# A delta-rule scan that feeds a feed-forward product: chunk 0's results written straight into x, tile 1's x fetched in two halves, and blank products in TensorE's early pauses

## The chip, the cores and the metric
One core of one Trainium2 chip. The metric is the device time of one execution in microseconds (us), median of several runs; lower is better.

## The reference
Three stages on 3072 tokens (4 batches of 768), 384 channels (8 heads of 48). The scan:

```python
for t in range(S):
    kt, vt, bt = (k_n[:, :, t], v[:, :, t], beta[:, :, t, None])
    y[:, :, t] = np.einsum('bhd,bhde->bhe', q[:, :, t], state)
    v_old = np.einsum('bhde,bhd->bhe', state, kt)
    state = state + bt[:, :, :, None] * np.einsum('bhd,bhe->bhde', kt, vt - v_old)
...
x = y.transpose(0, 2, 1, 3).reshape(B * S, H * D)       # 3072 x 384
r = np.maximum(x @ w_in, 0.0)                           # w_in 384 x 2048
x = (r * r) @ w_out
h = np.maximum(np.maximum(x @ w1, x @ w2), x @ w3)      # 384 x 768 each
out = h @ w_out2
```

## The kernel before
The scan is done in 12 chunks of 64 tokens; two chunks make one round, and one tile of 512 columns of x over all batches. For each round VectorE inverts 32x32 triangles, TensorE merges them (X, T), and for each chunk come the products Q (queries with keys), R and V (values), Y (the results) and S (the state). Each chunk's Y is split into a high and a low part, stored to scratch in DRAM and loaded again as x with channels on the partitions. The feed-forward products H (x times w_in, nine matmuls) and P (times w_out, nine matmuls) of tile t run interleaved with the chain of round t+1, in the order of one list, `plan`, that every engine's program follows. Tile 0 is worked in two halves of 256 columns, so that H of chunk 0 can begin before chunk 1 is done: H 0 to 15 need chunk 0, H 16 to 31 need chunk 1, and H 32 needs all of tile 1. Blank products (128x128 of zeros) are made by `keep_busy`.

Of the kernel before, what the change touches and what calls it, by code (L numbers as in the profile page):

```python
# [18 lines left out]
def build(nc, k_t, q_t, k_tc, q_tc, k_tok, v_tok, beta_blk, w_in, w_out, w1, w2, w3, w_out2, mask_in, out):  # L19
# [18 lines left out]
    with ExitStack() as ctx:  # L38
# [70 lines left out]

        QF = W_PARTS = 4  # L110
# [41 lines left out]
        y_p, yh_set, yl_set, st_y = sem("y_p"), sem("yh_set"), sem("yl_set"), sem("st_y")  # L152
        st_y0_hi = [sem("st_first_y_hi_g0"), sem("st_first_y_hi_g1")]
        st_y0_lo = [sem("st_first_y_lo_g0"), sem("st_first_y_lo_g1")]
        ld_x0, ld_x = [sem("ld_x0_first"), sem("ld_x0_second")], [sem(f"ld_x_{k}") for k in range(KM)]
# [56 lines left out]
        def chain(r):  # L212
            more = r + 1 < NR
            if r:
                out = [("X", r), ("T", r)]
                out += [("K", 2 * r + 2), ("K", 2 * r + 3)] if more else []
                if r == 1:
                    out[1], out[2] = out[2], out[1]
                for s in (2 * r, 2 * r + 1):
                    out += [("R", s), ("V", s), ("Q", s)] if s % 2 == 0 else [("Q", s), ("R", s), ("V", s)]  # L220
                    out += [("Y", s), ("S", s)]
                return out[:-8] + [("root", r + 1)] * more + out[-8:]
            return [("X", 0), ("lo", 0), ("lo", 1), ("lo", 2), ("T", 0), ("V", 0), ("root", 1), ("Y", 0), ("S", 0)]

        def chain_end():
            return [("Q", 1), ("R", 1), ("V", 1), ("Y", 1), ("S", 1)]
# [23 lines left out]
        EARLY, SWITCH = 0, 19  # L250
        plan = [("K", 0), ("K", 1), ("root", 0), ("norm", 0), ("K", 2), ("Q", 0), ("K", 3)] + chain(0)
        plan += [("part", f) for f in range(EARLY)] + [("x", 0)]
        for t in range(NR):
            steps = feed(t)
            if t == 0:
                first, rest = steps[:SWITCH], steps[SWITCH:]
                steps = merged(first, chain_end(), 2, 17) + merged(rest, chain(1), 0, len(rest) - 9) + [("x", 1)]
                for f in range(EARLY, NF):
                    steps.insert(steps.index(("H", f - EARLY)) + 1, ("part", f))
            elif t + 1 < NR:  # L260
                steps = merged(steps, chain(t + 1), 4 if t == 1 else 2, 27) + [("x", t + 1)]
# [18 lines left out]
        for point in ("X", "T", "V", "Y"):  # L280
            BANKS[point, 0] = (0, 1)
        BANKS["Q", 0] = BANKS["S", 0] = (2, 3)
# [25 lines left out]
        def vector_order():  # L308
# [5 lines left out]
            def fill(until):  # L314
                nonlocal ve
                while todo and free.get(todo[0][:3], 0) <= ve and ve + todo[0][3] <= until:
                    ve += todo[0][3]
                    out.append(todo.pop(0)[:3])
# [7 lines left out]
            for w in plan:  # L326
# [13 lines left out]
                if w == ("x", 0):  # L340
                    pe, opening = max(pe, 70.5), False
# [7 lines left out]
                if what in on_ve:  # L349
                    if what in us:  # L350
                        fill(pe - (0.0 if opening else 1.0))
                    ve = max(ve, pe) + on_ve[what]
                    if w not in (("R", 0), ("Q", 0), ("T", 0)):
# [12 lines left out]
        def emptied(what, n, half):  # L366
# [4 lines left out]
                    "S": [(s_set, 2 * n + half + 1)], "Y": [(yl_set, 2 * n + half + 1)]}[what]  # L371

        @block.sync
        def _(sp):
# [45 lines left out]
            def y_store(s):  # L420
                at = s // 2 * TT_ + s % 2 * NG * P
                for g in range(NG):
                    for src, dst, done, first in ((y_hi, yh_v, yh_set, st_y0_hi), (y_lo, yl_v, yl_set, st_y0_lo))[:2 if s else 1]:
                        sp.wait_ge(done, 2 * s + g + 1)
# [6 lines left out]
            def x_first(j):  # L431
# [52 lines left out]
            for what, i in plan:  # L484
# [5 lines left out]
                elif what == "Q" and 0 < i and i + 1 < NS:  # L490
                    q2_load(i + 1)
                elif what == "R" and i + 1 < NS:
# [5 lines left out]
                elif what == "Y":  # L498
                    if i > 1 and i + 2 < NS:
                        qb_load(i + 2)  # L500
                    y_store(i)
                    if i < 2:
                        x_first(i)
                    if i == 0:
                        sp.wait_ge(ld_x0[0], 64)
                    if i == 1:
                        qb_load(2)
                        qb_load(3)
                elif what == "x" and i:
                    x_load(i)  # L510
# [66 lines left out]
        def _(ae):  # L577
# [42 lines left out]
            def y_stored(s):  # L620

                if 1 <= s <= 2:
                    for g in range(NG):
                        ae.wait_ge(st_y0_hi[g], N_ST // 4 * s)
                elif s:
# [68 lines left out]
            for what, i in plan:  # L694
                if what == "root":
                    root(i)
                    if i == 0:
# [10 lines left out]
                elif what == "V":  # L708
                    values(i)
                elif what == "Y":  # L710
                    result_high(i)
                elif what == "S" and i == 0:
                    low_first()
# [56 lines left out]
        def _(ve):  # L770
# [200 lines left out]

            def result_low(s):
                if 1 <= s <= 2:
                    for g in range(NG):
                        ve.wait_ge(st_y0_lo[g], N_ST // 4 * s)
                elif s:
                    ve.wait_ge(st_y, N_ST * (s - 2))
                for g in range(NG):
                    ve.wait_ge(yh_set, 2 * s + g + 1)
# [14 lines left out]
            for what, i, m in ve_plan:  # L994
# [18 lines left out]
                elif what == "S":  # L1013
                    state(i)
                elif what == "Y":
# [37 lines left out]
        def _(pe):  # L1053
# [142 lines left out]

            def result(s):
# [4 lines left out]
                if s:  # L1202
                    pe.wait_ge(s_set, 2 * s)
                    for p in range(NP):
                        for g in range(NG):
                            for x in range(2):
                                rows = side(x, 0, D)
                                mm(banks[g][side(x, g, D), CK * p:CK * p + CK], st[rows, g, p, :],
                                   qb[rows, s % 2, g, p, :], p == 0, False)

                def point(p, g, x):
                    rows = side(x)
                    return mm(banks[g][side(x, g, D), CK * p:CK * p + CK], vr[rows, g, p, :], mt[rows, g, p, :],
                              s == 0 and p == 0, p == NP - 1)
# [3 lines left out]
            def hidden(i):  # L1218
                t, f = tile_of(i), i % NF
                if i < 2:  # L1220
                    free_bank(((("S", 0), 1), (("K", 2), 0))[i])
                else:
                    pe.wait_ge(relu_set, i - 1)
                if i == 0:
                    pe.wait_ge(w_lo_set, W_PARTS * KM)
                if i < N0 and f == 0:
                    pe.wait_ge(ld_x0[i // NF], 64)
                cols, tok = slice(P * f, P * f + P), cols_of(i)
                for k in range(KM):
                    if f == 0 and t:  # L1230
                        pe.wait_ge(ld_x[k], 32 * t)
# [20 lines left out]
            def keep_busy(count):  # L1252

                for _ in range(count):
                    mm(att[0][:, 0:P], blank[:, :], blank[:, :])
# [4 lines left out]
            for what, i in plan:  # L1260
                if what == "X" and i == 0:
                    free_banks("X", 0)
                    pe.wait_ge(inv_step, N_INV - 2)
                    keep_busy(10)
# [12 lines left out]
                elif what == "S":  # L1277
                    state(i)
                elif what == "Y":
# [3 lines left out]
                elif what == "P":  # L1283
                    project(i)

# [98 lines left out]
```

## Time and profile before

| what | value |
|---|---|
| median of 3 runs | 901.74 us (898.7 to 902.28) |
| the profiled execution | 899.78 us, its span 898.0 us |
| TensorE busy | 850.4 us, 95% of the span |
| VectorE busy | 425.3 us, 47% |
| ScalarE, GpSimd busy | 328.4 us (37%), 186.3 us (21%) |
| granted TensorE clock, mean | 0.968 of full speed |
| TensorE's waits for x_lo from DRAM | 9.6 us in three waits |

The page cuts the span into 40 slices of about 22 us. In them TensorE's busy tenths are `4349899999999999999999999999999999999998` and its clock `7568999999999999999999999999999999999999`: all that is not at nine tenths lies in the first four or five slices, the opening, where only the scan's first round is there to be worked on. From 200 us on TensorE is busy over 99% of the time up to the last stretch.

### The profile page before, as it was taken

How to read it: one execution, taken by the hardware profiler on the slowest of the kernel's cores; microseconds unless marked ns; L12 is line 12 of the kernel's file. 1: busy time of each engine (PE TensorE's matmuls, PEld its weight loads, DVE VectorE, ACT ScalarE, POOL GpSimd, SP SyncE). 2: the span in 40 equal slices, each digit the busy share in tenths (PEclk: the TensorE clock that was granted, in tenths of full speed). 3: DMA queues.
4: the chain of work that ended last, by engine and by line, in shares of the span. 5: the costliest groups of instructions: out<-in, count | busy, mean ns of one | idle time of the engine just before them, and what ended most of it. 6: DMA issues, size and time to landing. Idle time of an engine off the chain costs nothing.

```text
span 898.0 us, 23071 instructions
## 1 busy us (share of the span) xinstructions
PE 850.4 (95%) x10240; PEld 726.4 (81%) x10240; DVE 425.3 (47%) x602; ACT 328.4 (37%) x572; POOL 186.3 (21%) x159
## 2 busy tenths in 40 slices
PE   4349899999999999999999999999999999999998
PEld 4339899888888888878888887888888888888887
DVE  6987757844675587358741102223232322323332
ACT  3334454454335434543444446542121212212111
POOL 1166533132213231323132223410000000000000
PEclk7568999999999999999999999999999999999999
DMA  9532425502451245124503055020020202010011
GB/s 298 183 90 64 125 82 153 177 2 86 129 162 52 82 128 167 36 82 134 172 24 95 11 186 196 0 96 11 1 71 0 71 1 72 1 36 0 7 30 36
DMA packets 51667, 75.16 MB, mean 84 GB/s; under 512 B 5616, under 2 KB 33136, under 8 KB 51184
## 3 DMA queue, kind: packets, MB, share of 16 engines
q1 hardware_dynamic: 49856, 72.80, 27.1%
q8 instruction: 81, 1.33, 0.6%
q10 hardware_dynamic: 1712, 0.89, 0.4%
q14 instruction: 18, 0.15, 0.1%
HBM read 54.79 MB, written 18.87 MB: 82 GB/s over the span
## 4 chain that ended last, share of the span: by engine, by line
PE 88%; DVE 6%; DMA 3%; POOL 1%; issue 1%; ACT 1%; SPq 0%; ACTq 0%; POOLq 0%; DVEq 0%
PE att L1055 48%; PE acc L1055 40%; DMA x_lo<-x_lo_scratch 1%; POOL act_lo L559 1%; DMA w_raw<-in_w 1%; DVE tt L927 1%; DVE tb L910 1%; DVE rw L906 1%; DMA qb<-in_k_t 0%; DVE tx L918 0%; DVE gb L831 0%; DMA ka<-in_k_t 0%; DVE gb L796 0%; DMA x_lo_scratch<-y_lo 0%; DVE rw L895 0%
## 5 line engine op out<-in xcount | busy, mean ns | idle before, releaser
L559 POOL TENSOR_TENSOR act_lo<-act,act_hi 128x512 fp32r<-128x512 f32 (+1 forms) x112 | 134.7, 1204 | 370.5 <-ACT act_hi L579 356.9
L579 ACT ACTIVATE act_hi<-act 128x512 fp32r<-128x512 f32 (+1 forms) x142 | 82.8, 583 | 209.7 <-DVE act L1041 118.4
L1041 DVE TENSOR_TENSOR act<-att,act 128x512 f32<-128x512 f32 x72 | 49.8, 692 | 177.9 <-PE att L1055 177.9
L1055 PE MATMUL acc<-act_hi,w_out_hi 128*128 128x512 f32 (+1 forms) x336 | 126.0, 375 | 1.0 <-POOL act_lo L559 0.5
L1055 PE MATMUL acc<-act_lo,w_out_hi 128*128 128x512 f32 (+1 forms) x336 | 121.3, 361 | 0.0
L1055 PE MATMUL acc<-act_hi,w_out_lo 128*128 128x512 f32 (+1 forms) x336 | 121.3, 361 | 0.0
L1055 PEld LDWEIGHTS acc<-act_hi,w_out_hi 128*128 128x128 f32 x336 | 63.8, 190 | 14.1 <-POOL act_lo L559 3.5
L1055 PE MATMUL att<-x_hi,w_in_hi 128*128 128x512 f32 (+1 forms) x168 | 63.3, 377 | 9.6 <-DMA x_lo<-x_lo_scratch 9.6
L1055 PEld LDWEIGHTS acc<-act_hi,w_out_lo 128*128 128x128 f32 x336 | 63.9, 190 | 9.7
L1055 PEld LDWEIGHTS acc<-act_lo,w_out_hi 128*128 128x128 f32 x336 | 63.9, 190 | 8.4
L668 ACT ACTIVATE act<-act 128x512 f32<-128x512 f32 (+1 forms) x112 | 63.9, 571 | 3.6
L1055 PE MATMUL acc<-x_hi,w_in_hi 128*128 128x512 f32 (+1 forms) x168 | 63.4, 377 | 0.0
L1055 PE MATMUL att<-x_hi,w_lo 128*128 128x512 f32 x162 | 63.3, 391 | 0.0
L1055 PE MATMUL att<-w_in_hi,w_lo 128*128 128x512 f32 x162 | 63.3, 391 | 0.0
L1055 PE MATMUL att<-x_lo,w_hi 128*128 128x512 f32 x162 | 63.3, 391 | 0.0
L1055 PE MATMUL att<-w_in_lo,w_hi 128*128 128x512 f32 x162 | 63.3, 391 | 0.0
L1055 PE MATMUL att<-w_in_hi,w_hi 128*128 128x512 f32 x162 | 63.0, 389 | 0.0
L1055 PE MATMUL att<-x_hi,w_hi 128*128 128x512 f32 x162 | 63.0, 389 | 0.0
L1055 PE MATMUL acc<-x_lo,w_in_hi 128*128 128x512 f32 (+1 forms) x168 | 61.7, 367 | 0.0
L1055 PE MATMUL acc<-x_hi,w_in_lo 128*128 128x512 f32 (+1 forms) x168 | 61.4, 366 | 0.0
L1055 PE MATMUL att<-x_lo,w_in_hi 128*128 128x512 f32 (+1 forms) x168 | 61.0, 363 | 0.0
L1055 PE MATMUL att<-x_hi,w_in_lo 128*128 128x512 f32 (+1 forms) x168 | 61.0, 363 | 0.0
(124 smaller groups left out, 1511.6 us busy)
## 6 DMA issues: line engine op xcount, KB each, us to landing
kb<-in_k_t SPq DMA_DIRECT2D x26, 192.0 KB, 3.4
qb<-in_q_t SPq DMA_DIRECT2D x24, 192.0 KB, 3.5
bv<-in_v_tok SPq DMA_DIRECT2D x12, 384.0 KB, 3.0
kn<-in_k_tok SPq DMA_DIRECT2D x12, 384.0 KB, 3.9
x_hi_scratch<-y_hi SPq DMA_DIRECT2D x48, 96.0 KB, 2.2
x_scratch<-x_out SPq DMA_DIRECT2D x6, 768.0 KB, 3.7
out<-x_out SPq DMA_DIRECT2D x47, 96.0 KB, 2.2
x_lo_scratch<-y_lo SPq DMA_DIRECT2D x44, 96.0 KB, 2.2
```

What stands on the lines that cost most here:

```text
L559: nc.gpsimd.tensor_tensor(slot(act_lo, i), slot(act, i), slot(act_hi, i).bitcast(F32), ALU.subtract).then_inc(gl_set, 1)
L579: return nc.scalar.activation(dst, src, ACT.Copy, scale=scale)
L668: nc.scalar.activation(r, r, ACT.Square).then_inc(g_set, 1)
L906: nc.vector.tensor_tensor(view(rw, KW, 0, *dims), view(bt, SUB * SUB, lo * SUB, (0, SUB), (SUB, QR), (1, cnt)), view(rw, KW, Z, (SUB, SUB) ...
L910: nc.vector.tensor_reduce(out=view(tb, GW, SUB + lo, (BLK, SUB), (1, QR)), in_=view(rw, KW, 0, *dims), op=ALU.add, axis=AX_X, negate=True) ...
L927: nc.vector.transpose(tt[rows, :, cols].rearrange("p u i -> p i u"), gb[rows, :].rearrange("p (c i) -> p i c", i=BLK)).then_inc(tt_set, 1)
L1041: nc.vector.tensor_tensor(a, hid2[(3 * i + j) % 4][:, :], a, ALU.max).then_inc(max_set, 1)
L1055: return nc.tensor.matmul(dst, lhsT, rhs, start=start, stop=stop)
```

## The change
Chunk 0's results no longer go through DRAM. Values are copied into buffers of zeros (parts of `x_out`, `act` and `qb`, cleared by GpSimd), placed such that a product of 128 rows gives channels 0 to 127 of x in one bank; the 24 products of `first_result` fill three banks, and ScalarE and VectorE write x_hi and x_lo of 256 columns from them. ScalarE and VectorE make five padding copies each. S of chunk 0 moves behind the start of H. GpSimd makes the low parts of w_in in order of column quarters, and H waits for its own quarter. x of tile 1 is fetched in two halves, the first once chunk 2 is stored. The positions at which the chains are merged with H and P move (19 steps of H and P before the second round's chain become 28). TensorE gets blank products: 16 instead of 10 before X, 4 inside T, 8 after T, 6 after V, 5 after Y. `vector_order`, which sets VectorE's order by a model, is changed for these.

```diff
+        zeroed = [x_out[:, :], act[:, :, :].rearrange("p i c -> p (i c)"),
+                  qb[:, 0].rearrange("p g n t -> p (g n t)")[:, 0:TT_]]
+        padded = [buf.rearrange("p (e g b m) -> p e g b m", g=NG, b=NB, m=P) for buf in zeroed]
+        padded = [padded[0][:, e] for e in range(3)] + [padded[1][:, e] for e in range(2)] + [padded[2][:, 0]]
+        PIECES = [(n, k) for n in range(NP // NB) for k in range(2 * D * n // P, (2 * D * (n + 1) - 1) // P + 1)]
+        assert len(PIECES) == 6 and NP // NB * 2 * D == KM * P
...
-            return [("X", 0), ("lo", 0), ("lo", 1), ("lo", 2), ("T", 0), ("V", 0), ("root", 1), ("Y", 0), ("S", 0)]
+            return [("X", 0), ("lo", 0), ("lo", 1), ("lo", 2), ("lo", 3), ("T", 0), ("V", 0), ("Y", 0), ("root", 1)]
         def chain_end():
-            return [("Q", 1), ("R", 1), ("V", 1), ("Y", 1), ("S", 1)]
+            return [("S", 0), ("Q", 1), ("R", 1), ("V", 1), ("Y", 1), ("S", 1)]
...
-        EARLY, SWITCH = 0, 19
+        EARLY, SWITCH = 0, 28
...
-                steps = merged(first, chain_end(), 2, 17) + merged(rest, chain(1), 0, len(rest) - 9) + [("x", 1)]
+                steps = merged(first, chain_end(), 3, 24) + merged(rest, chain(1), 0, len(rest) - 7) + [("x", 1)]
...
-                steps = merged(steps, chain(t + 1), 4 if t == 1 else 2, 27) + [("x", t + 1)]
+                steps = merged(steps, chain(t + 1), 7 if t == 1 else 2, 28 if t == 1 else 27) + [("x", t + 1)]
...
-        for point in ("X", "T", "V", "Y"):
+        for point in ("X", "T", "V"):
             BANKS[point, 0] = (0, 1)
-        BANKS["Q", 0] = BANKS["S", 0] = (2, 3)
+        BANKS["Q", 0], BANKS["Y", 0] = (2, 3), (2, 0, 1)
...
+        def padded_values(x):
+            rows = slice(CK * x, CK * x + CK)
+            for e, (n, k) in enumerate(PIECES):
+                at = 2 * D * n + D * x - P * k
+                first, end = max(0, -at), min(D, P - at)
+                if first < end:
+                    src = four[rows, 0:NG, 0:NP * D].rearrange("p g (n b d) -> p n g b d", n=NP // NB, b=NB)
+                    yield padded[e][rows, :, :, at + first:at + end], src[:, n, :, :, first:end]
+        N_PAD = sum(1 for _ in padded_values(0))
...
+            def x_second():
                 for g in range(NG):
-                    sp.wait_ge(st_y0_hi[g], N_ST // 4 * (j + 1))
-                    cols = slice(P * (NG * j + g), P * (NG * j + g + 1))
-                    sp.dma_start(x_hi[:, :, cols].bitcast(F32), xh_v[:, :, cols]).then_inc(ld_x0[j], 16)
-                    if j:
-                        sp.wait_ge(st_y0_lo[g], N_ST // 4 * (j + 1))
-                        sp.dma_start(x_lo[:, :, cols].bitcast(F32), xl_v[:, :, cols]).then_inc(ld_x0[j], 16)
-            def x_load(t):
-                sp.wait_ge(st_y, N_ST * 2 * t)
-                sp.wait_ge(h_p, step0(t))
-                cols = slice(t * TT_, t * TT_ + TT_)
+                    cols = slice(P * (NG + g), P * (NG + g + 1))
+                    for done, buf, src in ((st_y0_hi, x_hi, xh_v), (st_y0_lo, x_lo, xl_v)):
+                        sp.wait_ge(done[g], N_ST // 4)
+                        sp.dma_start(buf[:, :, cols].bitcast(F32), src[:, :, cols]).then_inc(ld_x0, 16)
+            def x_load(t, to):
+                sp.wait_ge(st_y, N_ST * (2 * t - (to.stop < TT_)))
+                sp.wait_ge(h_p, NF if to.stop < TT_ else step0(t))
+                cols = slice(t * TT_ + to.start, t * TT_ + to.stop)
                 for k in range(KM):
-                    sp.dma_start(x_hi[:, k, :].bitcast(F32), xh_v[:, k, cols]).then_inc(ld_x[k], 16)
-                    sp.dma_start(x_lo[:, k, :].bitcast(F32), xl_v[:, k, cols]).then_inc(ld_x[k], 16)
+                    sp.dma_start(x_hi[:, k, to].bitcast(F32), xh_v[:, k, cols]).then_inc(ld_x[k], 16)
+                    sp.dma_start(x_lo[:, k, to].bitcast(F32), xl_v[:, k, cols]).then_inc(ld_x[k], 16)
...
+                    if i == 3:
+                        x_load(1, slice(0, HALF_T))
...
-                    x_load(i)
+                    x_load(i, slice(HALF_T if i == 1 else 0, TT_))
...
+            for n, buf in enumerate(zeroed):
+                if n == 2:
+                    pool.wait_ge(kq_p, 4)
+                nc.gpsimd.memset(buf, 0.0).then_inc(pad_set, 1)
...
-            def weights(n):
-                src, raw, hi, lo = pieces[n]
-                pool.wait_ge(w_hi_set, n + 1)
-                for part in range(W_PARTS):
+            def weights(part):
+                for n in range(KM):
+                    src, raw, hi, lo = pieces[n]
+                    pool.wait_ge(w_hi_set, n + 1)
...
+                else:
+                    ae.wait_ge(pad_set, 3)
+                    ae.wait_ge(v_p, 4)
+                    for dst, src in padded_values(0):
+                        copy(dst, src).then_inc(vp_set[0], 1)
+                    ae.wait_ge(vp_set[1], N_PAD)
...
-            def low_first():
-                yl_v = x1_lo.rearrange("(n x d) c -> x d n c", x=2, d=D)
-                for g in range(NG):
-                    at = P * g
-                    ae.wait_ge(yl_set, g + 1)
-                    for e in range(2):
-                        nc.scalar.dma_start(yl_v[(e + g) % 2][:, :, at:at + P],
-                                            y_lo[CK * e:CK * e + D, g].bitcast(F32).rearrange("d (n b) t -> d n (b t)", b=NB)
-                                            ).then_inc(st_y0_lo[g], 16)
-                key_scores(2)
-                key_scores(3)
-                xl_v = x1_lo.rearrange("(k p) c -> p k c", p=P)
-                for g in range(NG):
-                    ae.wait_ge(st_y0_lo[g], N_ST // 4)
-                    cols = slice(P * g, P * (g + 1))
-                    nc.scalar.dma_start(x_lo[:, :, cols].bitcast(F32), xl_v[:, :, cols]).then_inc(ld_x0[0], 16)
+            def x_first_high():
+                for k in range(KM):
+                    ae.wait_ge(y_p, k + 1)
+                    copy(x_hi[:, k, 0:HALF_T], BANKS["Y", 0][k][:, 0:HALF_T]).then_inc(xh0_set, 1)
...
+            def values_padded():
+                ve.wait_ge(pad_set, 3)
+                ve.wait_ge(v_p, 4)
+                for dst, src in padded_values(1):
+                    nc.vector.tensor_copy(dst, src).then_inc(vp_set[1], 1)
+            def x_first_low():
+                for k in range(KM):
+                    ve.wait_ge(xh0_set, k + 1)
+                    nc.vector.tensor_tensor(x_lo[:, k, 0:HALF_T], BANKS["Y", 0][k][:, 0:HALF_T],
+                                            x_hi[:, k, 0:HALF_T].bitcast(F32), ALU.subtract).then_inc(xl0_set, 1)
...
+                    if r == 0 and j:
+                        free_bank((("Q", 0), 1))
+                        keep_busy(4, hid[0])
...
+            def first_result():
+                pe.wait_ge(m_set, 2)
+                for done in vp_set:
+                    pe.wait_ge(done, N_PAD)
+                for k in range(KM):
+                    free_bank(BEFORE["Y", 0][k])
+                    mine = [e for e, piece in enumerate(PIECES) if piece[1] == k]
+                    for e in mine:
+                        for g in range(NG):
+                            for b in range(NB):
+                                col = CK * (NB * g + b)
+                                last = mm(BANKS["Y", 0][k][:, col:col + CK], padded[e][:, g, b, :],
+                                          mt[:, g, NB * PIECES[e][0] + b, :], (e, g, b) == (mine[0], 0, 0), (e, g, b) == (mine[-1], NG - 1, NB - 1))
+                    last.then_inc(y_p, 1 if k + 1 < KM else 2)
...
-                if i == 0:
-                    pe.wait_ge(w_lo_set, W_PARTS * KM)
-                if i < N0 and f == 0:
-                    pe.wait_ge(ld_x0[i // NF], 64)
+                if i < NF and f % (NF // W_PARTS) == 0:
+                    pe.wait_ge(w_lo_set, KM * (f // (NF // W_PARTS) + 1))
+                if i == NF:
+                    pe.wait_ge(ld_x0, 64)
                 cols, tok = slice(P * f, P * f + P), cols_of(i)
                 for k in range(KM):
+                    if i == 0:
+                        pe.wait_ge(xl0_set, k + 1)
...
+            OPENING_PAUSES = {"T": 8, "V": 6, "Y": 5}
...
-                    pe.wait_ge(inv_step, N_INV - 2)
-                    keep_busy(10)
+                    pe.wait_ge(inv_step, N_INV - 3)
+                    keep_busy(16)
...
+                if what in OPENING_PAUSES and i == 0:
+                    keep_busy(OPENING_PAUSES[what], hid[0])
```

## Rows read from the trace of the kernel before

**Rows 1.** Chain of waits, 0 to 110 us: start us, us, what (xcount of instructions).

```profile
54.27 0.86 ACT vr L579 x2
...
55.27 2.01 PE att L1055 x64
...
60.52 3.43 DMA x_lo_scratch<-y_lo
63.97 2.92 DMA x_lo<-x_lo_scratch
...
67.02 2.26 PE att L1055 x9
...
82.71 1.08 PE att L1055 x9
```

**Rows 2.** TensorE's waits, whole span: line, waited for, us in total, times, longest.

```profile
PE att L1055 <- DMA x_lo<-x_lo_scratch: 9.6, 3, 7.7
...
PE att L1055 <- DVE tx L918: 2.8, 2, 2.3
```

More of the change, by code:

```diff
@@ L152, in build @@
         y_p, yh_set, yl_set, st_y = sem("y_p"), sem("yh_set"), sem("yl_set"), sem("st_y")
+        pad_set, vp_set, xh0_set, xl0_set = sem("pad_set"), [sem("v_padded_0"), sem("v_padded_1")], sem("xh0_set"), sem("xl0_set")
         st_y0_hi = [sem("st_first_y_hi_g0"), sem("st_first_y_hi_g1")]
         st_y0_lo = [sem("st_first_y_lo_g0"), sem("st_first_y_lo_g1")]
-        ld_x0, ld_x = [sem("ld_x0_first"), sem("ld_x0_second")], [sem(f"ld_x_{k}") for k in range(KM)]
+        ld_x0, ld_x = sem("ld_x0_second"), [sem(f"ld_x_{k}") for k in range(KM)]
         h_p, relu_set, g_set, gh_set, gl_set = sem("h_p"), sem("relu_set"), sem("g_set"), sem("gh_set"), sem("gl_set")
@@ L315, in fill @@
                 nonlocal ve
-                while todo and free.get(todo[0][:3], 0) <= ve and ve + todo[0][3] <= until:
-                    ve += todo[0][3]
+                while todo and max(ve, free.get(todo[0][:3], 0)) + todo[0][3] <= until:
+                    ve = max(ve, free.get(todo[0][:3], 0)) + todo[0][3]
                     out.append(todo.pop(0)[:3])
@@ L340, in vector_order @@
                 if w == ("x", 0):
-                    pe, opening = max(pe, 70.5), False
+                    pe, opening = max(pe, 61.5), False
                 if what == "root":
@@ L348, in vector_order @@
                     free["gather", i // 2, 0] = pe + 1.6
-                if what in on_ve:
+                if what in on_ve or w == ("V", 0):
                     if what in us:
                         fill(pe - (0.0 if opening else 1.0))
-                    ve = max(ve, pe) + on_ve[what]
-                    if w not in (("R", 0), ("Q", 0), ("T", 0)):
+                    ve = max(ve, pe) + on_ve.get(what, 1.2)
+                    if w not in (("R", 0), ("Q", 0), ("T", 0)) and (what != "V" or i == 0):
                         out.append((what, i, 0))
@@ L370, in emptied @@
                     "R": [(r_set, 2 * n + half - 1)], "V": [(v_set, 2 * n + half + 1)],
-                    "S": [(s_set, 2 * n + half + 1)], "Y": [(yl_set, 2 * n + half + 1)]}[what]
+                    "S": [(s_set, 2 * n + half + 1)], "Y": [(yl_set, 2 * n + half - 1)] if n else [(xl0_set, half + 1)]}[what]
+        def padded_values(x):
[7 more added lines that the diff above has]
+        N_PAD = sum(1 for _ in padded_values(0))
         @block.sync
@@ L422, in y_store @@
                 for g in range(NG):
-                    for src, dst, done, first in ((y_hi, yh_v, yh_set, st_y0_hi), (y_lo, yl_v, yl_set, st_y0_lo))[:2 if s else 1]:
-                        sp.wait_ge(done, 2 * s + g + 1)
+                    for src, dst, done, first in ((y_hi, yh_v, yh_set, st_y0_hi), (y_lo, yl_v, yl_set, st_y0_lo)):
+                        sp.wait_ge(done, 2 * s + g - 1)
                         for e in range(2):
@@ L429, in y_store @@
                                          ).then_inc(st_y if s > 1 else first[g], 16)
-            def x_first(j):
+            def x_second():
                 for g in range(NG):
-                    sp.wait_ge(st_y0_hi[g], N_ST // 4 * (j + 1))
-                    cols = slice(P * (NG * j + g), P * (NG * j + g + 1))
-                    sp.dma_start(x_hi[:, :, cols].bitcast(F32), xh_v[:, :, cols]).then_inc(ld_x0[j], 16)
-                    if j:
-                        sp.wait_ge(st_y0_lo[g], N_ST // 4 * (j + 1))
-                        sp.dma_start(x_lo[:, :, cols].bitcast(F32), xl_v[:, :, cols]).then_inc(ld_x0[j], 16)
-            def x_load(t):
-                sp.wait_ge(st_y, N_ST * 2 * t)
-                sp.wait_ge(h_p, step0(t))
-                cols = slice(t * TT_, t * TT_ + TT_)
+                    cols = slice(P * (NG + g), P * (NG + g + 1))
[6 more added lines that the diff above has]
+                cols = slice(t * TT_ + to.start, t * TT_ + to.stop)
                 for k in range(KM):
-                    sp.dma_start(x_hi[:, k, :].bitcast(F32), xh_v[:, k, cols]).then_inc(ld_x[k], 16)
-                    sp.dma_start(x_lo[:, k, :].bitcast(F32), xl_v[:, k, cols]).then_inc(ld_x[k], 16)
+                    sp.dma_start(x_hi[:, k, to].bitcast(F32), xh_v[:, k, cols]).then_inc(ld_x[k], 16)
+                    sp.dma_start(x_lo[:, k, to].bitcast(F32), xl_v[:, k, cols]).then_inc(ld_x[k], 16)
             def x2_store(t):
@@ L500, in _ @@
                         qb_load(i + 2)
-                    y_store(i)
-                    if i < 2:
-                        x_first(i)
-                    if i == 0:
-                        sp.wait_ge(ld_x0[0], 64)
+                    if i:
+                        y_store(i)
                     if i == 1:
+                        x_second()
                         qb_load(2)
@@ L620, in y_stored @@
             def y_stored(s):
-                if 1 <= s <= 2:
+                if s == 2:
                     for g in range(NG):
-                        ae.wait_ge(st_y0_hi[g], N_ST // 4 * s)
-                elif s:
+                        ae.wait_ge(st_y0_hi[g], N_ST // 4)
+                elif s > 2:
                     ae.wait_ge(st_y, N_ST * (s - 2))
-            def low_first():
-                yl_v = x1_lo.rearrange("(n x d) c -> x d n c", x=2, d=D)
-                for g in range(NG):
-                    at = P * g
-                    ae.wait_ge(yl_set, g + 1)
-                    for e in range(2):
-                        nc.scalar.dma_start(yl_v[(e + g) % 2][:, :, at:at + P],
-                                            y_lo[CK * e:CK * e + D, g].bitcast(F32).rearrange("d (n b) t -> d n (b t)", b=NB)
-                                            ).then_inc(st_y0_lo[g], 16)
-                key_scores(2)
-                key_scores(3)
-                xl_v = x1_lo.rearrange("(k p) c -> p k c", p=P)
-                for g in range(NG):
-                    ae.wait_ge(st_y0_lo[g], N_ST // 4)
-                    cols = slice(P * g, P * (g + 1))
-                    nc.scalar.dma_start(x_lo[:, :, cols].bitcast(F32), xl_v[:, :, cols]).then_inc(ld_x0[0], 16)
+            def x_first_high():
+                for k in range(KM):
+                    ae.wait_ge(y_p, k + 1)
+                    copy(x_hi[:, k, 0:HALF_T], BANKS["Y", 0][k][:, 0:HALF_T]).then_inc(xh0_set, 1)
             def result_high(s):
@@ L696, in _ @@
                     root(i)
+                    if i == 1:
+                        key_scores(2)
+                        key_scores(3)
                     if i == 0:
@@ L709, in _ @@
                     values(i)
+                elif what == "Y" and i == 0:
+                    x_first_high()
                 elif what == "Y":
                     result_high(i)
-                elif what == "S" and i == 0:
-                    low_first()
                 elif what == "weights2":
@@ L970, in state @@
                                             st[0:CK + D, g], ALU.add).then_inc(s_set, 1)
+            def values_padded():
[8 more added lines that the diff above has]
+                                            x_hi[:, k, 0:HALF_T].bitcast(F32), ALU.subtract).then_inc(xl0_set, 1)
             def result_low(s):
-                if 1 <= s <= 2:
+                if s == 2:
                     for g in range(NG):
-                        ve.wait_ge(st_y0_lo[g], N_ST // 4 * s)
-                elif s:
+                        ve.wait_ge(st_y0_lo[g], N_ST // 4)
+                elif s > 2:
                     ve.wait_ge(st_y, N_ST * (s - 2))
                 for g in range(NG):
-                    ve.wait_ge(yh_set, 2 * s + g + 1)
+                    ve.wait_ge(yh_set, 2 * s + g - 1)
                     nc.vector.tensor_tensor(y_lo[0:CK + D, g], of_bank(BANKS["Y", s][g][0:CK + D, :], CK),
@@ L1014, in _ @@
                     state(i)
+                elif what == "V":
+                    values_padded()
+                elif what == "Y" and i == 0:
+                    x_first_low()
                 elif what == "Y":
@@ L1201, in result @@
                 banks = BANKS["Y", s]
[L1202 to L1209, printed above, removed]
+                pe.wait_ge(s_set, 2 * s)
+                for p in range(NP):
+                    for g in range(NG):
+                        for x in range(2):
+                            rows = side(x, 0, D)
+                            mm(banks[g][side(x, g, D), CK * p:CK * p + CK], st[rows, g, p, :],
+                               qb[rows, s % 2, g, p, :], p == 0, False)
                 def point(p, g, x):
                     rows = side(x)
-                    return mm(banks[g][side(x, g, D), CK * p:CK * p + CK], vr[rows, g, p, :], mt[rows, g, p, :],
-                              s == 0 and p == 0, p == NP - 1)
+                    return mm(banks[g][side(x, g, D), CK * p:CK * p + CK], vr[rows, g, p, :], mt[rows, g, p, :], False,
+                              p == NP - 1)
                 pairs(point, y_p)
@@ L1220, in hidden @@
                 if i < 2:
-                    free_bank(((("S", 0), 1), (("K", 2), 0))[i])
+                    free_bank(((("Q", 0), 1), (("K", 2), 0))[i])
                 else:
                     pe.wait_ge(relu_set, i - 1)
-                if i == 0:
-                    pe.wait_ge(w_lo_set, W_PARTS * KM)
-                if i < N0 and f == 0:
-                    pe.wait_ge(ld_x0[i // NF], 64)
+                if i < NF and f % (NF // W_PARTS) == 0:
+                    pe.wait_ge(w_lo_set, KM * (f // (NF // W_PARTS) + 1))
+                if i == NF:
+                    pe.wait_ge(ld_x0, 64)
                 cols, tok = slice(P * f, P * f + P), cols_of(i)
                 for k in range(KM):
+                    if i == 0:
+                        pe.wait_ge(xl0_set, k + 1)
                     if f == 0 and t:
-                        pe.wait_ge(ld_x[k], 32 * t)
+                        pe.wait_ge(ld_x[k], 32 * t + 32)
                     last = split_product(in_bank(hid[i % 2], i), w_in_hi[:, k, cols], w_in_lo[:, k, cols],
@@ L1250, in project, with keep_busy @@
                 last.then_inc(acc_p, 1)
-            def keep_busy(count):
+            def keep_busy(count, bank=att[0]):
                 for _ in range(count):
-                    mm(att[0][:, 0:P], blank[:, :], blank[:, :])
+                    mm(bank[:, 0:P], blank[:, :], blank[:, :])
+            OPENING_PAUSES = {"T": 8, "V": 6, "Y": 5}
             pe.wait_ge(zeros_set, 1)
@@ L1278, in _ @@
                     state(i)
+                elif what == "Y" and i == 0:
+                    first_result()
                 elif what == "Y":
```

## The prediction
> TensorE bounds the kernel from about 67 us on; ahead of that, and in a few gaps up to 177 us, it waits for the scan. The change acts on those gaps.
>
> The largest is the way of chunk 0's results through DRAM. Before, the values are ready at 55.13 us, the results are multiplied for 2.01 us, stored in 3.43 us and loaded in 2.92 us, and the first H starts at 67.02 us [rows 1]. After, V still ends at about 54.3 us. Five padding copies of half a value copy's size take perhaps 1.5 us where two took 0.86 [rows 1]. The 24 products are as long a work as the old 64, by estimate 2.5 us, and the split of the last bank with the blank products behind adds about 1 us. H starts near 59 us: 8 us won. The first nine products of H took 2.26 us against 1.08 us for the same nine later [rows 1], since the clock was at its lower level after the pause; about five microseconds of work ran so. If the blank products keep the clock up, that gives back another 2 us. S of chunk 0 now costs about 1 us of full time.
>
> At tile 1, the waits for x_lo beside the 7.7 us one are 1.9 us, and the clock dips behind them; a fetch in halves wins perhaps 2 to 3 us. The wait of 2.3 us for VectorE's tx [rows 2] falls before work that can be moved ahead of it: nine more steps of 1.08 us now stand before it, which absorb the 8 us, so the earlier start isn't simply lost in a longer wait there. It may grow by 1 or 2 us. H 16 now has only some eight steps after Y of chunk 1 to cover a round trip of 6.35 us plus the splits, and may wait 1 to 2 us.
>
> Sum: -8 -2 +1 -2.5 +1.5, about -10 us: 891.5 us.
>
> The strongest way to the other side: the padding copies and the moved chain hold VectorE back, so that tx comes 5 us later, H 16 waits for the whole round trip and each wait lowers the clock again; what was won is paid back and the time is about 905 us.
>
> I expect 891.5 us, between 886.5 and 897.5. Chances: faster 0.87, within half a per cent 0.09, slower 0.04.

## The result and the profile after

The change made the kernel slower by about half a per cent.

| | before | after |
|---|---|---|
| median | 899.83 us (898.39 to 902.3, 15 runs) | 904.63 us (902.44 to 907.92, 15 runs) |
| ratio | | 1.0052, 95% interval 1.004 to 1.0065 |
| the profiled execution, its span | 899.78 us, 898.0 us | 903.53 us, 901.7 us |
| TensorE busy | 850.4 us | 861.8 us |
| VectorE busy | 425.3 us | 438.8 us |
| granted TensorE clock, mean | 0.968 | 0.977 |

The opening did get fuller and its clock higher, as the page of the kernel after shows in its 40 slices (22.5 us each; busy tenths, and the clock in tenths):

```profile
PE   4499899999999999999999999999999999999998
...
PEclk7689999999999999999999999999999999999999
```

The third slice is at 9 tenths of TensorE's time where it was at 4, and the clock of the third and fourth slice is 8 and 9 tenths where it was 6 and 8. The answer to [rows 1] in the chain of waits of the kernel after (start, duration, what), 40 to 70 us:

```profile
45.37 11.07 PE att L1094 x227
56.44 0.20 issue
56.63 5.56 PE att L1094 x48
...
62.21 0.39 ACT x_hi L605
...
62.63 0.42 DVE x_lo L1004
...
63.09 1.26 DVE gb L819
```

No transfer stands between the results and x any more. But the 24 products of the results (48 records) take 5.56 us where the old 64 took 2.01 us [rows 1]. The first H starts at 63.10 us, 3.9 us before its old time of 67.02 us.

Where did those 3.9 us go? ScalarE's copies into x_out follow the last P of a tile and so mark the end of tiles 0, 1 and 2. Timeline of ScalarE in the kernel before (start, duration, instruction):

```profile
173.77 1.57 ACT L579 ACTIVATE x_out<-acc 128x512 f32<-128x512 f32 x3 [3.04 <-PE acc L1055]
266.73 1.58 ACT L579 ACTIVATE x_out<-acc 128x512 f32<-128x512 f32 x3 [3.79 <-PE acc L1055]
355.59 1.58 ACT L579 ACTIVATE x_out<-acc 128x512 f32<-128x512 f32 x3 [3.79 <-PE acc L1055]
```

The same in the kernel after:

```profile
172.87 1.58 ACT L605 ACTIVATE x_out<-acc 128x512 f32<-128x512 f32 x3 [3.03 <-PE acc L1094]
267.23 1.57 ACT L605 ACTIVATE x_out<-acc 128x512 f32<-128x512 f32 x3 [3.80 <-PE acc L1094]
359.12 1.58 ACT L605 ACTIVATE x_out<-acc 128x512 f32<-128x512 f32 x3 [3.80 <-PE acc L1094]
```

Read as differences, after less before: -0.9, +0.5 and +3.5 us. In between it stood better once: the first P of tile 1 starts at 179.59 us for 183.79 us, 4.2 us ahead, since the halves of x came in time. So 3.0 us were lost in tile 0, 3.3 us won at tile 1's start, 4.7 us lost in the rest of tile 1 and 3.0 us in tile 2, most of it at its start (its first P is already 2.5 us late, at 275.18 us for 272.65 us). Behind that little moves: the last store of x_scratch is issued at 602.7 us for 599.0 us. TensorE's waits in the kernel after (line, waited for, us in total, times, longest), the answer to [rows 2], first 60 to 120 us:

```profile
PE att L1094 <- DMA x_lo<-x_lo_scratch: 1.9, 1, 1.9
PE att L1094 <- DVE tx L941: 1.5, 1, 1.5
PE acc L1094 <- ACT am L605: 0.7, 1, 0.7
PE att L1094 <- ACT act L686: 0.4, 1, 0.4
PE acc L1094 <- POOL w_out_lo L578: 0.3, 1, 0.3
```

and then 120 to 320 us:

```profile
PE att L1094 <- DMA ka<-in_k_t: 2.2, 2, 2.0
PE att L1094 <- DMA x_lo<-x_lo_scratch: 1.4, 4, 0.5
PE att L1094 <- DVE tt L950: 0.9, 1, 0.9
PE att L1094 <- DVE tx L941: 0.6, 1, 0.6
```

In the second stretch the kernel before had only this:

```profile
PE att L1055 <- DMA x_lo<-x_lo_scratch: 1.9, 2, 1.6
```

That is its wait for x of tile 1. The waits for ka at 207 us (ka is the buffer of keys that the products of keys with keys, K, and of queries with keys, Q, share) and for x of tile 2 at 267 us are new, and both stand far behind the opening. Behind the wait for ka the clock fell as well (stretch, length, busy and instructions, clock, DMA share, GB/s):

```profile
210.00:215.00 5.00, 5.00 (x41) 0.66 0.29 79
```

Before, it was 1.00 there. TensorE was busy all through this stretch, so by estimate 34% of its 5 us, 1.7 us, were lost. With the waits for ka (2.0 us) and for tt (0.9 us) that makes 4.6 of the 4.7 us lost in the rest of tile 1. In tile 2 the waits are 2.0 us of the 3.0 us; the other 1.0 us stays open.

What feeds these stages is VectorE's inversion. It begins with the norm, small operations that scale the round's matrix by a square root from ScalarE, and ends with transposes: tx, which X needs, and tt, which T and V need. tx of round 1 was ready at 104.10 us and is now at 112.93 us; tx of round 2 was ready at 180.6 us and is now at 191.7 us. For round 2, VectorE's timeline in the kernel before has the norm (its first line is the one that writes sq) here:

```profile
132.94 1.29 DVE L952 TENSOR_TENSOR mt<-att,mask 128x512 f32<-128x512 f32 x2 [0.90 <-PE att L1055]
134.15 0.17 DVE L805 TENSOR_SCALAR sq<-sq 128x32 f32<-128x32 f32 x1
...
178.61 2.02 DVE L918 STREAM_TRANSPOSE tx<-gb 128x1024 f32<-128x1024 f32 x1
```

In the kernel after it reads:

```profile
138.70 1.29 DVE L975 TENSOR_TENSOR mt<-att,mask 128x512 f32<-128x512 f32 x2
143.54 1.29 DVE L1015 TENSOR_TENSOR y_lo<-att,y_hi 112x512 fp32r<-112x512 f32 x2 [3.55 <-ACT y_hi L605]
146.57 1.02 DVE L992 TENSOR_TENSOR st<-att,st 112x384 f32<-112x384 f32 x2 [1.74 <-PE att L1094]
150.16 1.29 DVE L975 TENSOR_TENSOR mt<-att,mask 128x512 f32<-128x512 f32 x2 [2.56 <-PE att L1094]
153.59 1.02 DVE L983 TENSOR_TENSOR bv<-bv,att 128x384 f32<-128x384 f32 x2 [2.14 <-PE att L1094]
154.52 0.18 DVE L828 TENSOR_SCALAR sq<-sq 128x32 f32<-128x32 f32 x1
...
189.61 2.11 DVE L941 STREAM_TRANSPOSE tx<-gb 128x1024 f32<-128x1024 f32 x1
```

ScalarE's square root, the norm's input, was done at 138.97 us (it starts at 138.71 and takes 0.26). The norm runs at 154.52 us, and VectorE stands idle for 3.55 + 1.74 + 2.56 + 2.14 = 10.0 us in between. It could not take the norm: its order is a fixed list, and that list now has the norm behind Y and S of chunk 2 and Q and R of chunk 3. Before, it stood directly behind Q of chunk 2. (Another 6.6 us of the norm's lateness come ahead of that: the gather before it, VectorE's three transposes of the key products, begins at 132.59 us for 125.93 us, since R of chunk 2 comes later.)

What moved the norm can be read from the two programs, which make the list before anything runs. The positions in `plan` did it: with SWITCH, the number of steps of H and P before round 1's chain, put back from 28 to 19 and all else as after, the list has the norm behind Q of chunk 2 again. With `vector_order` put back whole and the new positions kept, the norm stays behind R of chunk 3. No kernel with SWITCH alone put back was timed.

### The profile page after: what moved, and what is told of

Its sections match the earlier page's. It is cut to its first block, busy times and chain, and to the rows that moved or that the text cites. A ratio compares the mean times of both kernels' runs of the same rounds, so it can differ in the third digit from the quotient of the medians.

```text
span 901.7 us, 23168 instructions
## 1 busy us (share of the span) xinstructions
PE 861.8 (96%) x10282; PEld 735.1 (82%) x10282; DVE 438.8 (49%) x608; ACT 329.3 (37%) x578; POOL 188.8 (21%) x162
## 4 chain that ended last, share of the span: by engine, by line
PE 84%; DVE 9%; DMA 2%; issue 1%; POOL 1%; ACT 1%; SPq 1%; POOLq 0%; DVEq 0%; ACTq 0%
PE att L1094 48%; PE acc L1094 36%; DVE rw L918 1%; DVE rw L929 1%; DVE rw L923 1%; DVE tb L933 1%; POOL act_lo L585 1%; DMA ka<-in_k_t 1%; DMA w_raw<-in_w 1%; DVE tx L941 1%; DVE gb L854 1%; DVE gb L819 1%; SPq L450 1%; DVE tt L950 0%; DMA x_lo<-x_lo_scratch 0%
```

## The experiments

All are the kernel after with the edit shown. X, T, Q, R, V, Y, S are the products of the chain as named above. Each was timed beside the kernel before, at 900.3 us (13 runs) in the first four and 900.45 us (12 runs) in the last two.

### Tile 1's chain back at its old steps

```diff
-                steps = merged(steps, chain(t + 1), 7 if t == 1 else 2, 28 if t == 1 else 27) + [("x", t + 1)]
+                steps = merged(steps, chain(t + 1), 4 if t == 1 else 2, 27) + [("x", t + 1)]
```

> The kernel after, with one line put back: the second round's chain in tile 1 is merged from step 4 to step 27, as before, in place of 7 to 28. Theory A (VectorE's inversions are late, 8.8 us at the first tx of round 1 and 11.1 us at that of round 2, and the plan was moved to make room for them): TensorE reaches X of round 2 some 6 us sooner than in the kernel after and waits there 4 to 6 us for tx, which lands at 191.7 us as before; the waits for ka (1.98 us) and for x of tile 2 (1.2 us) shrink; the sum is no better, 902 to 907 us. Theory B (the moved positions alone cost the 4.7 us in tile 1 and the 3 us at the start of tile 2): those waits vanish and nothing takes their place, 896 to 899 us.

Measured: 907.08 us (905.08 to 908.17, 4 runs), ratio 1.0075 (1.0055 to 1.0094). TensorE's waits of this kernel, 120 to 320 us:

```profile
PE att L1094 <- DVE tx L941: 7.8, 1, 7.8
PE att L1094 <- DMA x_lo<-x_lo_scratch: 0.3, 1, 0.3
```

The waits for ka and (but for 0.3 us) for x of tile 2 are gone, but X of round 2, reached at 185.71 us, stands until tx comes. Theory A holds: the late steps 7 to 28 were room for a late VectorE. The wait was longer than the 4 to 6 us expected, and it cost the clock too, here in the windows of TensorE behind it (columns as above):

```profile
190.00:195.00 5.00, 1.52 (x57) 0.50 0.00 0
195.00:200.00 5.00, 5.00 (x86) 0.50 0.01 3
```

Tile 1 ended at 273.72 us for 267.23 us in the kernel after; the time came out at the upper end of the 902 to 907 us expected.

### VectorE's work for round 1 taken ahead

```diff
-            return [("X", 0), ("lo", 0), ("lo", 1), ("lo", 2), ("lo", 3), ("T", 0), ("V", 0), ("Y", 0), ("root", 1)]
+            return [("X", 0), ("lo", 0), ("lo", 1), ("lo", 2), ("lo", 3), ("T", 0), ("V", 0), ("root", 1), ("Y", 0)]
...
+        EARLY_WORK = [("norm", 1, 0), ("inv", 1, 0)]
+        ve_plan = [w for w in ve_plan if w not in EARLY_WORK]
...
                                             x_hi[:, k, 0:HALF_T].bitcast(F32), ALU.subtract).then_inc(xl0_set, 1)
+                    if k == 0:
+                        norm(1)
+                    elif k == 1:
+                        invert(1, 0)
```

(The lines that place ScalarE's copies of the key scores of chunks 2 and 3 are left out: these copies stand behind the split of x here.)

> The kernel after, with VectorE's and ScalarE's work for round 1 taken ahead: the third gather and the square root stand before the split of chunk 0's results, the norm and the first product of the inversion between its three parts. All plan positions stay. Theory A: the inversion's second product starts some 4.5 us sooner (63.5 for 68.1 us), a part of it before GpSimd starts again at 67.8 us, and tx of round 1 is ready at 106 to 109 us for 112.9; the wait of 1.5 us at X of round 1 vanishes, tx of round 2 comes 2 to 5 us sooner, and the time is 900 to 903 us, 1 to 4 us under the kernel after. Theory B: tx comes sooner but the time stays at 904 to 905 us.

Measured: 905.09 us (904.06 to 906.81, 4 runs), ratio 1.0059 (1.004 to 1.0078). The first half of the expectation held in kind: tx of round 1 was ready at 110.42 us, 2.5 us sooner, though not at the 106 to 109 us expected; the wait at X of round 1 vanished, and tile 0 ended at 170.28 us for 172.87 us, a gain of 2.6 us. The time did not follow: tile 1 ended at 268.29 us for 267.23 us. This kernel's waits, 60 to 320 us:

```profile
PE att L1099 <- DMA x_lo<-x_lo_scratch: 3.3, 4, 1.8
PE att L1099 <- DMA ka<-in_k_t: 2.3, 1, 2.3
PE att L1099 <- DVE tx L942: 2.3, 2, 1.7
```

tx of round 2 came only 1.1 us sooner (190.6 us), as its norm again stood behind R of chunk 3 (151.93 us), so TensorE waited 1.7 us there. The clock was 0.63 from 190 to 195 us and 0.69 from 195 to 200 us behind this wait, where the kernel after had 1.00. What the opening won, round 2 took back. Theory A in its first form, lateness handed down from the opening, doesn't hold here: round 2 is late for a reason of its own.

### GpSimd's low part of w_out cut to one column

```diff
-                nc.gpsimd.tensor_tensor(w_out_lo[:, f, :], w_out_raw[:, f, :], w_out_hi[:, f, :].bitcast(F32),
+                nc.gpsimd.tensor_tensor(w_out_lo[:, f, 0:1], w_out_raw[:, f, 0:1], w_out_hi[:, f, 0:1].bitcast(F32),
...
-                    last = split_product(acc[m][:, tok], w_out_hi[:, f, cols], w_out_lo[:, f, cols],
+                    last = split_product(acc[m][:, tok], w_out_hi[:, f, cols], w_out_hi[:, f, cols],
```

> The kernel after, with GpSimd's 16 operations for the low part of w_out cut from 384 columns to one, and P reading the high part of w_out in its place: the low part of w_out is left out of the result, TensorE's work is unchanged in count and shape. Theory A with contention (VectorE's products of two operands in SBUF take longer while GpSimd runs: 1.93 us for 1.23 us, 0.75 for 0.18): GpSimd is busy about 16 us less between 68 and 105 us, the products of round 1's inversion take 3 to 5 us less in sum, tx of round 1 is ready at 108 to 110 us, and the time is 900 to 903 us. If the longer products have another cause, they keep their durations and the time stays at 904 to 905 us.

Here the low part of w_out is left out of the result, with TensorE's work unchanged in count and shape. Measured: 901.68 us (897.84 to 907.75, 10 runs), ratio 1.0026 (1.0003 to 1.0048). VectorE's timeline in this kernel:

```profile
90.57 1.22 DVE L918 TENSOR_TENSOR rw<-tb,gb 128x1024 f32<-128x1024 f32 x1
91.83 1.22 DVE L923 TENSOR_REDUCE rw<-rw 128x64 f32<-128x1024 f32 x1
93.08 0.96 DVE L918 TENSOR_TENSOR rw<-tb,gb 128x768 f32<-128x768 f32 x1
```

and the same products in the kernel after:

```profile
90.55 1.93 DVE L918 TENSOR_TENSOR rw<-tb,gb 128x1024 f32<-128x1024 f32 x1
...
93.77 1.74 DVE L918 TENSOR_TENSOR rw<-tb,gb 128x768 f32<-128x768 f32 x1
```

So the longer products do come from GpSimd's work beside them. From 66 to 113 us GpSimd is busy 19.8 us here for 31.9 us, and VectorE 35.5 us for 40.5 us. Yet tx of round 1 is ready at 113.05 us, no sooner, against an expected 108 to 110 us: the first H came 1.7 us later in this execution, and most of the freed time became waits of VectorE for TensorE and ScalarE (9.6 us of them, 5.1 us in the kernel after). The time fell by 2 to 3 us, but this kernel's interval overlaps that of the kernel after (1.004 to 1.0065): what the contention costs the whole kernel stays open.

### No added blank products

```diff
-                    pe.wait_ge(inv_step, N_INV - 3)
-                    keep_busy(16)
+                    pe.wait_ge(inv_step, N_INV - 2)
+                    keep_busy(10)
...
-                        keep_busy(4, hid[0])
...
-            OPENING_PAUSES = {"T": 8, "V": 6, "Y": 5}
+            OPENING_PAUSES = {}
```

> The kernel after without the blank products that it adds (10 before X at the old point, none inside T or behind T, V and Y). If they hold more than they give: V starts at about 51.9 us instead of 53.8, the first H at about 61 us, and the time is 902 to 903 us. If they pay by the clock: chunk 0's 24 products, 5.6 us at full clock, run at the lower level and take 8 to 11 us, H starts at 65 to 68 us with a lower clock for its first 5 us, and the time is 907 to 911 us.

Measured: 913.58 us (910.89 to 915.02, 4 runs), ratio 1.0146 (1.0124 to 1.0168). TensorE's timeline of this kernel, its 24 products and the first H:

```profile
56.40 5.35 PE L1094 MATMUL att<-mt,x_out 128*128 128x64 f32 x24 [1.70 <-DVE qb L999]
61.55 3.62 PE L1094 MATMUL att<-mt,act 128*128 128x64 f32 x16
64.96 1.91 PE L1094 MATMUL att<-mt,qb 128*128 128x64 f32 x8
66.64 0.56 PE L1094 MATMUL att<-x_hi,w_in_hi 128*128 128x256 f32 x1
```

From 50 to 75 us the granted clock was 0.50, the lower level of 1.2 GHz, and the products took 10.2 us (56.40 to 66.64) for 5.6 us. The blank products are what makes the new way of the results pay at all: without them H starts at its old time (66.64 us for 67.02 us) and runs on at the lower clock. The time lies 2.6 us above the worse of the two ranges expected.

### VectorE's order of round 2 put back, with tile 1's steps put back and without

```diff
         ve_plan = vector_order()
+        moved = [w for w in ve_plan if w[1] == 2 and (w[0] == "norm" or w[0] == "inv" and w[2] < 25)]
+        ve_plan = [w for w in ve_plan if w not in moved]
+        for place, count in ((("Q", 2), 1), (("Y", 2), 7), (("S", 2), 5), (("Q", 3), 4), (("R", 3), 8), (("Y", 3), 1)):
+            at = ve_plan.index((*place, 0)) + 1
+            ve_plan[at:at] = moved[:count]
+            moved = moved[count:]
+        assert not moved
```

This gives round 2's norm and the first 25 steps of its inversion the places that they have in the kernel before's list. The first kernel has also the edit of the first experiment, the second has this alone.

> The kernel after with tile 1's chain merged from step 4 to 27 as before, and VectorE's static order for round 2 as it stood before: norm of round 2 directly behind Q of chunk 2 and the first 25 steps of the inversion between Y, S, Q, R and Y that follow, in place of all of it behind R of chunk 3. Nothing of the opening is touched. Theory A, refined (what costs is that VectorE stands idle from 140 to 154 us with round 2's norm ready since 139 us, because its order has the norm behind four tasks of the chain): tx of round 2 is ready at 180 to 186 us in place of 193.3 us, the wait of 7.8 us at X of round 2 vanishes, the waits for ka and for x of tile 2 stay away as in the kernel with tile 1's positions put back, and the time is 896 to 900 us, at or under the kernel before. Rival D (round 2's inversion is long for want of VectorE's time, busy as it is from 160 us on, and its order matters little): tx comes at 190 us or later and the time stays at 904 to 907 us.

> The kernel after with VectorE's static order for round 2 as in the other kernel of this pair, and tile 1's chain left at steps 7 to 28. Theory A, refined: tx of round 2 is ready by 186 us but TensorE comes for it at 192 us as before, so little is won: the wait of 0.85 us for tt goes, the wait of 2 us for ka (chain items too dense for one buffer) and those of 1.2 us for x of tile 2 stay, and the time is 902.5 to 904.5 us. The order and the positions pay together only. Rival D: 904 to 905 us with tx at 190 us or later.

Measured: both together 896.25 us (895.33 to 896.97, 4 runs), ratio 0.9949 (0.9933 to 0.9964). The order alone 903.49 us (901.25 to 907.5, 9 runs), ratio 1.0038 (1.002 to 1.0056). VectorE's timeline in the kernel with both:

```profile
138.64 1.29 DVE L982 TENSOR_TENSOR mt<-att,mask 128x512 f32<-128x512 f32 x2
139.85 0.17 DVE L835 TENSOR_SCALAR sq<-sq 128x32 f32<-128x32 f32 x1
...
180.02 2.12 DVE L948 STREAM_TRANSPOSE tx<-gb 128x1024 f32<-128x1024 f32 x1
```

The norm runs 14.7 us sooner and tx is ready at 182.14 us, ahead of TensorE, which comes for it at 185.70 us. All that TensorE waits for from 120 to 320 us in this kernel is

```profile
PE att L1101 <- issue: 0.3, 1, 0.3
```

and its tiles end at 173.19, 262.46 and 351.43 us. Against the kernel before that is -0.6, -4.3 and -4.2 us: what was won at tile 1's start is kept. With the order alone tx was ready at 183.07 us, but X was reached only at 192.75 us, and the waits for ka and x stayed; so did that for tt (0.9 us), which was expected to go:

```profile
PE att L1101 <- DMA x_lo<-x_lo_scratch: 2.5, 5, 1.0
PE att L1101 <- DMA ka<-in_k_t: 2.2, 2, 1.9
```

The four kernels form a square:

| tile 1's chain | VectorE's order of round 2 as after | as before |
|---|---|---|
| steps 7 to 28 | 904.63 us | 903.49 us |
| steps 4 to 27 | 907.08 us | 896.25 us |

Steps alone +2.5 us, order alone -1.1 us, both -8.4 us; the kernel before stood at 899.83, 900.3 and 900.45 us in the three sets that this compares. Rival D is out: VectorE had the time, it lacked the order. Theory B, that the steps alone cost the time, is out as well: the steps cost 7.2 us, but only once the order is right.

## Why the prediction was wrong

The forecast was 891.5 us, about 10 us less than the 901.74 us then known for the kernel before, with 0.87 for faster. Measured were 904.63 us for 899.83 us before, ratio 1.0052 (1.004 to 1.0065).

**The main cause of the outcome.** The changed plan gave VectorE a fixed order in which the norm of round 2, the first part of its inversion, comes behind R of chunk 3, where before it came behind Q of chunk 2. VectorE stood idle 10.0 us between 140 and 154 us with the norm's input ready since 139 us, and tx, the inversion's result that TensorE's merging product X of round 2 needs, was ready at 191.7 us for 180.6 us before. The change made room for that by placing the chain of scan products that runs among tile 1's feed-forward products H and P late (steps 7 to 28 for 4 to 27), which squeezed the chain and cost TensorE new waits, 2.0 us for the key buffer ka at 207 us and 1.2 us for x of tile 2 at 267 us, and behind the first of them a clock of 0.66 from 210 to 215 us, where it was 1.00 before. With both the order of round 2 and the steps put back, and all else of the change as it was, the kernel took 896.25 us, 0.9949 of before (0.9933 to 0.9964). With only the steps put back it took 907.08 us, as TensorE stood 7.8 us at X of round 2; with only the order put back 903.49 us. So the two together cost 8.4 us, and the rest of the change is worth about 4 us. In the 896.25 us kernel round 2's norm still began 5.7 us later than before (139.85 us for 134.15 us), and TensorE waited for nothing of it.

**The step that failed: the path was taken to end at 177 us.** The prediction said that the change acts on the gaps up to 177 us, and treated the wait for tx as one that nine more steps of H and P would absorb. It summed TensorE's gaps and took VectorE's order for what it had been; no term priced a new order. Yet the nine steps themselves made one: in the lists that the programs make, putting these nine steps back is enough to bring round 2's norm back behind Q of chunk 2, and putting back `vector_order`, which the diff changed too, is not. (That is read from the programs; no kernel with only the nine steps put back was timed.) The prediction held up to tile 1's start in sign (4.2 us ahead at its first P); by the end of tile 1 the kernel was 0.5 us behind, and by the end of tile 2 it was 3.5 us behind. It was a cost of the plan at 140 to 300 us, not of the padding.

**Chunk 0's results past DRAM: right way, half the size.** Forecast: H starts near 59 us, 8 us won. Measured: 63.10 us, 3.9 us won. The mis-sized term is the 24 products, estimated at 2.5 us and measured at 5.56 us. The rest of the way came out near its terms: the padding copies took 1.3 us for 1.5 us, the last split with the blank products behind it 0.9 us for 1 us. The estimate took the work of the old 64 products for a measure, 2.01 us; a product of 128 rows by 128 weight columns with 64 moving columns took 0.23 us, and a blank one with 128 moving columns as much (five in the 1.1 us from 62.01 to 63.10 us), so its cost isn't in its 64 columns. The Trainium skill, page "TensorE: Matmul & The Clock Gate", section "LDWEIGHTS (loading the stationary operand)", has a load take its columns divided by 1.2 in ns; for 48 loads of 128 columns that is, as an estimate by this page, 5.1 us, and the trace agrees within 10%. The eight blank products behind T added to it: tt, which V needs, was ready at 51.62 us, and V started at 53.76 us, behind the blank products; without the added blank products it started at 52.75 us.

**The clock in the opening: right.** Forecast: the blank products keep it up, 2 us won. The granted clock was 1.00 from 55 to 110 us, the upper level of 2.4 GHz, where before it was 0.50 from 65 to 70 us; the first H gained about 2.2 us by it. Without the added blank products it was 0.50 from 50 to 75 us, the 24 products took 10.2 us, and the kernel took 913.58 us.

**Tile 1's x in halves: the gain came, a little larger.** Forecast 2 to 3 us, measured 3.3 us. The lead grew from 0.9 us at the end of tile 0 to 4.2 us at the first P of tile 1; the wait for x_lo shrank from 1.9 to 0.2 us, and the clock, 0.90 and 0.93 before from 170 to 190 us, was 1.00. The fetch in halves and the new positions of the chain changed together; neither was run alone.

**H 16, the first that needs chunk 1's results: right.** A wait of 1 to 2 us was forecast, and 1.9 us measured.

**tx of round 1: the wait absorbed, but for another reason.** The prediction let nine more steps absorb an H that starts 8 us sooner, and allowed the wait of 2.3 us to grow to 3 or 4 us. It shrank to 1.5 us. But H started only 3.9 us sooner; what the nine steps absorbed was a tx that came 8.8 us late (112.93 us for 104.10 us), and the prediction had no term for that. There are two reasons for it. The norm of round 1 began at 64.66 us for 59.09 us, as VectorE's third gather stood behind the split of x. And the inversion's products ran beside GpSimd, which makes them longer (below). Before, GpSimd was idle in just this time, as the windows of GpSimd show (stretch, length, busy and instructions, clock, DMA share, GB/s):

```profile
60.00:70.00 10.00, 0.00 (x0) 0.60 0.69 187
```

After, it is busy from 67.83 us on. TensorE's pause had been VectorE's undisturbed time. With round 1's norm and the first product of its inversion taken ahead in VectorE's order, the wait at X of round 1 vanished and tile 0 ended 2.6 us sooner, yet the kernel took 905.09 us: round 2's norm kept its place, and TensorE waited 1.7 us at X of round 2, with a clock of 0.63 from 190 to 195 us behind it.

Of the 3.0 us lost in tile 0, S of chunk 0, moved out of the pause, is 1.6 us, the waits are 2.4 us more (4.8 for 2.4 us), and the higher clock of the first H gives back about 2.2 us (24 matmuls a step of 0.12 us apart in place of 0.21 us). That leaves about 1 us which no run isolates. S of chunk 0 had been put at 1 us.

The rival that was named had the padding copies and the moved chain hold VectorE back, tx 5 us later, H 16 waiting for a whole round trip through DRAM, each wait lowering the clock, and 905 us. Its number came within half a microsecond of the median; its mechanism was half right. The moved chain did hold VectorE back (tx of round 1 came 8.8 us later, that of round 2 11.1 us), and the clock did fall behind a new wait (0.66 from 210 to 215 us). But the padding copies took only 1.3 us (55.12 to 56.38 us), H 16 waited 1.9 us, the wait for tx of round 1 shrank, and the loss came in tiles 1 and 2. So the close number is in part luck.

## What to carry to other kernels

Where a program fixes every engine's order ahead of time, a moved step is also a new order for all other engines, even if the code that makes the order is left as it was. Print each engine's list before and after, and compare them past the stretch that the change is about, to the next place where one engine waits for another. The sign in a trace is an engine that is idle while an instruction further down its list has had its last input for long. A gap on TensorE may be the time in which others catch up; before it is filled, ask who works in it and against whom they will then run. Two faults can hide each other: here putting one back made the kernel 2.5 us slower, putting the other back won 1.1 us, and both together won 8.4 us. Put each back alone and both together before either is judged.

## What the hardware showed beyond what was expected

VectorE's products of two operands in SBUF took longer while GpSimd ran. An fp32 product of 128x1024 took 1.23 us in the kernel before and 1.93 us in the kernel after, 128x768 0.96 and 1.74 us; with GpSimd's operation cut to one column they took 1.22 and 0.96 us. Over round 1's inversion these products took 21.0 us for 14.4 us, some 7 us more, and 14.9 us with GpSimd's operation cut. Reductions with one input, 128x1024, kept their 1.22 us in all three. A copy of 128x256, with one input too, took 0.66 us for 0.39 us, and 0.38 us with GpSimd's operation cut. The Trainium skill, "GPSIMD Engine Reference", section "Specifications", says that GpSimd shares its SBUF interfaces with VectorE and contends with instructions that have two SBUF inputs; the traces agree. The small ones suffer most by share: 128x16 took 0.75 us for 0.18 us.

An fp32 product of 128 rows and 128 weight columns cost 0.23 us for 64 moving columns and 0.22 us for 128, at the upper clock.

A wait on TensorE cost more than its length where the clock fell behind it. With tile 1's steps alone put back, TensorE stood 7.8 us at X of round 2; the granted clock was 0.50, the lower level of 1.2 GHz, from 190 to 200 us, though TensorE was busy all through the second half of that.
